# Soft-MoE slot weights: which matrix stays resident, row normalisation moved, expert start in quarters

### What does this kernel compute?

```python
# x: (4, 3584, 192); weight_gen: (4, 3584, 8, 7); float32
w = softmax(weight_gen, axis=-1)                        # per token and head, 7 taps
x = einsum('bshk,bskhg->bshg', w, windows_of_7(x))      # causal, zeros ahead of each sequence
x = x.reshape(14336, 192)
# soft MoE: 8 experts of 4 slots, F = 1024
logits = x @ phi                                        # (14336, 32)
d = softmax(logits, axis=0)                             # over all tokens
slot_in = (d.T @ x).reshape(8, 4, 192)
slot_out[e] = relu(slot_in[e] @ w1[e]) @ w2[e]
x = softmax(logits, axis=1) @ slot_out
# top-1 MoE over 8 experts, F = 1024
e_idx = argmax(x @ w_gate, axis=1)
out = gate * sigmoid(x @ w_output_gate)[e_idx] * (relu(x @ w1[e_idx]) @ w2[e_idx])
```

### Which lines change?

The slot MLP's w1 is resident for all eight experts (sw1); of its w2, two experts are loaded during the chunk loop (sw2a) and six after it, in two transfers (sw2b). The softmax rows are not divided any more: exp(logit) is split as it is, the gate logits are multiplied by the row's inverse sum, and the sum goes into the coefficient (gds). The expert's gs and w2s are made in quarters. The halo of the first chunk is zeroed whole on GpSimd and then loaded in eight transfers, four of them issued by ScalarE, behind the load of x. In the chunk loop the chunk maximum is taken behind the third product. Smaller: so is copied by ScalarE and VectorE in four copies each, with the fourfold repetition in the copy; the last block's output is stored in four parts.

```diff
@@ loads (sync)
+                    sp.dma_start(x_raw[:, 0, HALO * D:], x_d[:, 0:J * D]).then_inc(x_in[0], 16)
+                    sp.wait_ge(halo_set, 1)
+                    for b in range(nb):
+                        lo, hi = b * PB + 1, b * PB + 1 + HL
                         sp.dma_start(x_raw[lo:hi, 0, 0:HALO * D], x_d[lo - 1:hi - 1, (T - HALO) * D:T * D]).then_inc(halo_in, 16)
-                    sp.dma_start(x_raw[:, 0, HALO * D:], x_d[:, 0:J * D]).then_inc(x_in[0], 16)
...
-                for e in (2 * (c - 2), 2 * (c - 2) + 1):
-                    sp.dma_start(sw1a[:, e], sw1_d[:, e]).then_inc(sw1a_in, 16)
+                sp.dma_start(sw2a[:, c - 2], sw2_d[:, c - 2]).then_inc(sw2_in, 16)
...
-                sp.dma_start(sw2[:, bass.ds(c - 4, 1)], sw2_d[:, bass.ds(c - 4, 1)]).then_inc(sw2_in, 16)
+                sp.dma_start(sw1[:, bass.ds(c - 4, 1)], sw1_d[:, bass.ds(c - 4, 1)]).then_inc(sw1_in, 16)
...
-            sp.dma_start(sw1b[:, :, :, :], sw1_d[:, E // 2:E]).then_inc(sw1b_in, 16)
+            sp.dma_start(sw2b[:, 0:E // 2 - E2], sw2_d[:, E2:E // 2]).then_inc(sw2b_in[0], 16)
+            sp.dma_start(sw2b[:, E // 2 - E2:], sw2_d[:, E // 2:]).then_inc(sw2b_in[1], 16)
...
-            with sp.Fori(0, NBLK) as b:
+            with sp.Fori(0, NBLK - 1) as b:
                 store(b, 0)
-            sp.wait_ge(out_done, NBLK * 16)
+            for s in range(B):
+                t = (NBLK - 1) * B + s
+                sp.wait_ge(y_sb, t + 1)
+                sp.dma_start(out_d[:, t * D:(t + 1) * D], y_all[:, t * D:(t + 1) * D]).then_inc(out_done, 16)
+            sp.wait_ge(out_done, NOUT)
@@ gpsimd
-            nc.gpsimd.memset(x_raw[0:1, 0, 0:HALO * D], 0.0).then_inc(halo_set, 1)
+            nc.gpsimd.memset(x_raw[:, 0, 0:HALO * D], 0.0).then_inc(halo_set, 1)
...
-            nc.gpsimd.memset(x_raw[PB:PB + 1, 0, 0:HALO * D], 0.0).then_inc(halo_set, 1)
@@ scalar
+            act.wait_ge(halo_set, 1)
+            for b in range(nb):
+                lo, hi = b * PB + 1 + HL, (b + 1) * PB
+                nc.scalar.dma_start(x_raw[lo:hi, 0, 0:HALO * D], x_d[lo - 1:hi - 1, (T - HALO) * D:T * D]).then_inc(halo_in, 16)
...
+            for e in range(E // 2):
+                nc.scalar.copy(so[:, :, :, e * S:(e + 1) * S], so_view(0, e).unsqueeze(2).broadcast_to([DH, 2, B, S])).then_inc(so_sb, 1)
@@ tensor
 def down(g):
-                pe.wait_ge(sw2_in, 16 * E)
+                pe.wait_ge(sw2_in, 16 * E2)
+                pe.wait_ge(sw2b_in[g], 16)
...
+                def slot_weights(k):
+                    pe.wait_ge(w1e_in[k // 2], 16 * (n + 1))
+                    for a in range(2):
+                        mm = nc.tensor.matmul(p_y[k][:, 0:GW], so[:, a].rearrange("p r m -> p (r m)"),
+                                              w1e[:, a, k * GW:(k + 1) * GW], start=(a == 0), stop=(a == 1))
+                    mm.then_inc(gs_ps, 1)
+                slot_weights(0)
+                slot_weights(1)
+                pe.wait_ge(gs_lo, NG * n + 1)
                 hidden(0, 0, 0, n)
                 hidden(0, 0, 1, n)
-                if isinstance(n, int):
-                    keep_warm(2)
+                slot_weights(2)
+                slot_weights(3)
@@ vector
-                        dve.wait_ge(halo_set, 2)
-                        dve.wait_ge(halo_z, nb - 2)
+                        dve.wait_ge(halo_in, 2 * nb * 16)
...
-                def normed():
-                    dve.wait_ge(r_rec, q + 1)
-                    nc.vector.tensor_tensor(v, v, rrc[:, :].unsqueeze(2).broadcast_to([P, TQ, M]), ALU.mult).then_inc(r_c, 1)
...
+                if live(c):
+                    product(c, par, 2)
                 if live(c - 1):
                     chunk_max(c - 1)
                     new_max(c - 1, 1 - par)
-                if live(c):
-                    product(c, par, 2)
...
-            dve.wait_ge(halo_in, 32)
-            for b in range(2, nb):
-                nc.vector.memset(x_raw[b * PB:b * PB + 1, 0, 0:HALO * D], 0.0).then_inc(halo_z, 1)
```

More of the change, by code:

```diff
@@ L40 @@
 XB = JD // P
+E2 = 2
 BK = 512
@@ L45 @@
 NH = -(-B * D // BK)
+NG = 4
+GW = F // NG
 EPS = 1e-9
@@ L62, in mixed_experts @@
     PB = seq // T
-    HL = 16
+    NOUT = (NBLK - 1 + B) * 16
+    HL = PB // 2
     x_d = x.rearrange("b (q t) d -> (b q) (t d)", t=T)
@@ L134, in mixed_experts @@
         rmx = place("rmx", [P, 28])
-        rsm = place("rsm", [P, 28])
-        rrc = place("rrc", [P, 28])
+        rsm = place("rsm", [P, T])
+        rrc = place("rrc", [P, T])
+        gds = place("gds", [P, B])
         ogs = place("ogs", [P, T, E])
@@ L171, in mixed_experts @@
         r3 = max(r3, o, r3a + 2 * D * 4)
-        sw2, o = at("sw2", r3, [P, E, FC, D])
-        sw1a, o = at("sw1a", o, [DH, E // 2, 2, F])
+        sw1, o = at("sw1", r3, [DH, E, 2, F])
+        sw2a, o = at("sw2a", o, [P, E2, FC, D])
         w_exp, o = at("w_exp", o, [P, 2, J * H * KS])
@@ L214, in mixed_experts @@
             sem(n) for n in ("cm_sb", "nm_sb", "al_sb", "dT_sb", "dT_ps", "dx_sb", "s_ps", "s_sb"))
-        sw2_in = sem("sw2_in")
-        sw1a_in, sw1b_in = sem("sw1a_in"), sem("sw1b_in")
+        sw1_in, sw2_in = sem("sw1_in"), sem("sw2_in")
+        sw2b_in = [sem("sw2b_in0"), sem("sw2b_in1")]
         part_set, nq_sb, nq_ps, nt_sb, nt_ps, lag_sb, lag_ex, rg_sb = (
@@ L222, in mixed_experts @@
                              "ys_ps", "ys_sb", "so_ps", "so_sb"))
-        r_max, r_sub, r_exp, r_sum, r_rec, r_c, r_hi, r_lo = (
-            sem(n) for n in ("r_max", "r_sub", "r_exp", "r_sum", "r_rec", "r_c", "r_hi", "r_lo"))
+        r_max, r_sub, r_exp, r_sum, r_rec, r_hi, r_lo = (
+            sem(n) for n in ("r_max", "r_sub", "r_exp", "r_sum", "r_rec", "r_hi", "r_lo"))
         gg_ps, gg_hi, gg_lo = sem("gg_ps"), sem("gg_hi"), sem("gg_lo")
         ct_tok, ct_ps, ct_sb = sem("ct_tok"), sem("ct_ps"), sem("ct_sb")
-        g_ps, g_sb, g_max, g_sh, g_ex, g_v, g_vm, g_oh, g_den, g_o1, g_dd, g_rd, g_og, g_cm, g_coef = (
-            sem("g_" + n) for n in ("ps", "sb", "max", "sh", "ex", "v", "vm", "oh", "den", "o1", "dd", "rd", "og",
+        g_ps, g_sb, g_max, g_sh, g_ex, g_v, g_vm, g_oh, g_den, g_o1, g_ds, g_dd, g_rd, g_og, g_cm, g_coef = (
+            sem("g_" + n) for n in ("ps", "sb", "max", "sh", "ex", "v", "vm", "oh", "den", "o1", "ds", "dd", "rd", "og",
                                     "cm", "coef"))
@@ L234, in mixed_experts @@
         gs_ps, gs_hi, gs_lo = (sem(n) for n in ("gs_ps", "gs_hi", "gs_lo"))
-        w2_hi = [sem("w2_hi0"), sem("w2_hi1")]
-        w2_lo = [sem("w2_lo0"), sem("w2_lo1")]
+        w2_hi = [sem(f"w2_hi{k}") for k in range(NG)]
+        w2_lo = [sem(f"w2_lo{k}") for k in range(NG)]
         h_ps, hi_sb, lo_sb = (sem(n) for n in ("h_ps", "hi_sb", "lo_sb"))
@@ L241, in mixed_experts @@
         out_done = sem("out_done")
+        ys_sb2, so_sb2 = sem("ys_sb2"), sem("so_sb2")
         block = ctx.enter_context(nc.Block())
@@ L251, in final, with so_view @@
             return isinstance(c, int) and c == C - 1
+        def so_view(g, q):
+            v = bank[g][0:DH, 0:2 * P].rearrange("p (a x) -> p a x", a=2)
+            e = (E // 2) * g + q
+            return v[:, :, q * M + e * S:q * M + (e + 1) * S]
         def drain(c):
@@ L322, in _ @@
             sp.wait_ge(x_ps, NB * C)
-            sp.dma_start(sw1b[:, :, :, :], sw1_d[:, E // 2:E]).then_inc(sw1b_in, 16)
+            sp.dma_start(sw2b[:, 0:E // 2 - E2], sw2_d[:, E2:E // 2]).then_inc(sw2b_in[0], 16)
+            sp.dma_start(sw2b[:, E // 2 - E2:], sw2_d[:, E // 2:]).then_inc(sw2b_in[1], 16)
             def load_expert(e, n):
-                wait_for(sp, gs_ps, 2 * n)
-                wait_for(sp, w2_lo[0], n)
-                wait_for(sp, w2_lo[1], n)
+                wait_for(sp, gs_ps, NG * n)
+                for k in range(NG):
+                    wait_for(sp, w2_lo[k], n)
                 for k in range(2):
@@ L436, in w2_cut @@
             def w2_cut(n):
[L438 to L443, removed]
+                for k in range(1, NG):
+                    v = slice(k * FC // NG, (k + 1) * FC // NG)
+                    pool.wait_ge(w2_hi[k], n + 1)
+                    nc.gpsimd.tensor_tensor(w2s[:, v, D:2 * D], w2e[:, v, :], w2s[:, v, 0:D].bitcast(F32),
+                                            ALU.subtract).then_inc(w2_lo[k], 1)
+            row_cut(0)
+            row_cut(1)
             pool.wait_ge(r_lo, 1)
@@ L447, in _ @@
             copy_block(1, 1, 0)
+            row_cut(2)
             row_cut(3)
@@ L479, in row_hi @@
             def row_hi(q):
-                act.wait_ge(r_c, q + 1)
+                act.wait_ge(r_exp, q + 1)
                 v = slice(q * TQ, (q + 1) * TQ)
@@ L549, in hT_evac @@
                 nc.scalar.copy(h_sT[:, g, k * BK:(k + 1) * BK], bank[4 + k][:, :]).then_inc(hT_sb, 1)
+            row_hi(0)
+            relu_rows(0, 0)
             row_exp(2)
+            relu_rows(0, 1)
             row_hi(1)
```

(102 more changed lines are left out.)

42 lines of the change are left out of this document (14 added, 28 removed).

### What does the profiler show before the change?

One profiled execution on the slowest core, in us unless ns is written; L12 is line 12 of the kernel. 1 busy time (PEld: TensorE's weight loads), 2 busy tenths in 40 slices (PEclk: granted clock), 3 DMA queues, 4 the chain that ended last, 5 costly groups with the idle time before them and its releaser, 6 DMA issues.

```text
span 572.7 us, 13032 instructions
## 1 busy us (share of the span) xinstructions
PE 539.9 (94%) x4232; PEld 493.6 (86%) x4232; DVE 441.8 (77%) x927; ACT 290.4 (51%) x674; POOL 169.2 (30%) x104
## 2 busy tenths in 40 slices
PE   1999999999999889999999999999999999999995
PEld 1888888888888537699999999999999999999994
DVE  6789999989998671477777777777777777777775
ACT  2143443443443543455655566555665556555662
POOL 5958877888873033200000000000000000000000
PEclk9999999999999979999999999999999999999999
DMA  7469545566320720300010001000010000100010
GB/s 244 155 185 268 176 168 178 209 221 218 122 97 2 164 59 12 99 29 29 29 55 27 27 27 48 35 27 27 27 55 27 27 27 27 55 27 27 27 52 34
DMA packets 20521, 48.04 MB, mean 84 GB/s; under 512 B 2064, under 2 KB 13072, under 8 KB 18831
## 3 DMA queue, kind: packets, MB, share of 16 engines
q1 hardware_dynamic: 20494, 47.71, 25.2%
HBM read 36.69 MB, written 11.01 MB: 83 GB/s over the span
## 4 chain that ended last, share of the span: by engine, by line
PE 74%; DVE 11%; issue 7%; DMA 4%; ACT 3%; POOL 0%; DVEq 0%; SPq 0%; ACTq 0%; POOLq 0%
PE bank L893 29%; PE bank L895 14%; PE bank L882 10%; PE bank L671 8%; DVE prod L992 5%; DMA sw1b<-in_moe_w 3%; PE bank L713 3%; PE bank L855 2%; PE bank L873 2%; PE bank L720 2%; DVE bank L966 1%; ACT xcT L490 1%; DVE bank L970 1%; PE bank L739 1%; PE bank L807 1%
## 5 line engine op out<-in xcount | busy, mean ns | idle before, releaser
L893 PE MATMUL bank<-w2s,h_hi 128*128 128x384 f32 x896 | 266.1, 353 | 0.0
L895 PE MATMUL bank<-w2s,h_lo 128*128 128x192 f32 x896 | 224.3, 250 | 0.0
L1251 DVE SCALAR_TENSOR_TENSOR h_lo<-bank,h_hi 128x512 fp32r<-128x512 f32 x224 | 154.9, 692 | 49.7 <-ACT h_hi L620 44.4
L620 ACT ACTIVATE h_hi<-bank 128x512 fp32r<-128x512 f32 x224 | 135.0, 603 | 98.4 <-PE bank L882 95.1
L895 PEld LDWEIGHTS bank<-w2s,h_lo 128*128 128x128 f32 x896 | 170.4, 190 | 9.2
L893 PEld LDWEIGHTS bank<-w2s,h_hi 128*128 128x128 f32 x896 | 168.9, 189 | 0.1
L671 PE MATMUL bank<-ident,prod 128*128 128x128 f32 x1020 | 121.2, 274 | 4.9 <-DVE prod L992 4.8
L671 PEld LDWEIGHTS bank<-ident,prod 128*128 128x128 f32 x1020 | 111.9, 141 | 13.1 <-DVE prod L992 8.5
L992 DVE TENSOR_TENSOR prod<-x_raw,bank 128x1536 f32<-128x1536 f32 x70 | 121.0, 1746 | 0.3 <-DVE x_raw L1125 0.2
L426 POOL COPY c_tok<-c_hl 128x512 f32 (+1 forms) x28 | 17.1, 614 | 269.4 <-PE bank L855 266.1
L882 PE MATMUL bank<-cT,gs 128*128 128x512 f32 x224 | 94.6, 423 | 0.1
(11 more groups left out here) (132 smaller groups left out, 445.3 us busy)
## 6 DMA issues: line engine op xcount, KB each, us to landing
x_raw<-in_x SPq DMA_DIRECT2D x13, 1344.0 KB, 5.7
out<-y_all SPq DMA_DIRECT2D x28, 384.0 KB, 2.3
sw<-in_moe_w SPq DMA_DIRECT2D x8, 768.0 KB, 7.5
w_raw<-in_weight_gen SPq DMA_DIRECT2D x14, 224.0 KB, 7.4
sw1a<-in_moe_w SPq DMA_DIRECT2D x4, 768.0 KB, 10.7
sw1b<-in_moe_w SPq DMA_DIRECT2D x1, 3072.0 KB, 17.0
x_raw<-in_x SPq DMA_DIRECT2D x1, 768.0 KB, 6.9
w1e<-in_moe_w SPq DMA_DIRECT2D x2, 384.0 KB, 4.2
```

The costliest lines, as they stand in the source:

```text
L620: nc.scalar.activation(h_hi[:, fc % 4, :], p_h[fc % 2][:, :], ACT.Relu).then_inc(hi_sb, 1)
L893: nc.tensor.matmul(p_y[s][:, 0:2 * D], h_hi[:, fc % 4, s * P:(s + 1) * P], w2s[:, fc, :], start=(fc == 0), stop=False)
L895: mm = nc.tensor.matmul(p_y[s][:, D:2 * D], h_lo[:, fc % 4, s * P:(s + 1) * P], w2s[:, fc, 0:D], start=False, stop=(fc == FC - 1))
L1251: nc.vector.scalar_tensor_tensor(h_lo[:, fc % 4, :], p_h[fc % 2][:, :], 0.0, h_hi[:, fc % 4, :].bitcast(F32), ALU.max, ALU.subtract).then_ ...
```

### What were the times without the change?

| what | before |
|---|---|
| time, median of 3 runs | 574.28 us |
| profiled execution, its time | 574.55 us |
| profiled execution, span | 572.7 us |
| TensorE busy | 539.9 us (94%) |
| VectorE busy | 441.8 us (77%) |
| ScalarE busy | 290.4 us (51%) |
| GpSimd busy | 169.2 us (30%) |
| mean granted TensorE clock | 0.992 of full |
| read from HBM / written | 36.69 MB / 11.01 MB |

### What was predicted before the run?

TensorE, busy 94% of the span, was taken as the bound, with gains only before 275 us. Terms 5.4 + 4.2 + 1.4 + 0.8 + 0.3 + 0.7 = 12.8 us gave 561.5 us, range 557.5 to 567.0 us.

### Did it help?

The kernel now needs 3.1% less time.

The changed kernel takes 556.75 us (median of 4 runs, 555.59 to 557.21) against 574.49 us before; the ratio is 0.969, 95% interval 0.966 to 0.972. The profiled execution took 555.0 us of span, against 572.7 us.

The account below looks back on a forecast made before the run.

Parts of the forecast that it names:

- Chunk loop: Chunk loop: third product put ahead breaks the ring of DVE's logT wait and TensorE's products wait; 0.35 us for 12 chunks, 4.2 us.
- The row normalisation that goes is off the path: Softmax rows: the dropped normalisation was said to be off the path and got no term in the sum.
- Slot MLP: Slot MLP: with all w1 resident, ups run without the 2.6 us wait, at full clock; down(1) starts about 211.8 us; 5.4 us.
- The part on the load: Late load of six experts' w2, 4.72 MB, replacing w1's: its last part is wanted only at down(1); costs next to nothing.
- case for a slower kernel: w2 load at about 120 GB/s lands near 228 us, down(1) 11 us later, loop gives nothing: about 582 us; slower, chance 0.03.
- two landing times: Late w2 load: lands at about 212.5 us at 213 GB/s, or about 206 us at 307 GB/s.
- Start: Kernel start: the two halo memsets on DVE go, but the x load lands at about 9 us; 1.4 us.
- Gate and expert start: After the slot MLP: split so copies give 0.3 us, the quartered expert start 0.8 us.
- Last stores: Kernel end: four smaller last stores give 0.7 us.

### Why was the prediction right in direction and short by 4.75 us?

The forecast was 561.5 us, 12.8 us below the 574.28 us before. The time fell from 574.5 to 556.75 us. The largest single cause is the place of the chunk maximum: put back in the changed kernel it gave 564.46 us, moved alone in the kernel before it gave 566.99 us, so 7.6 to 7.7 us of the 17.7 us. The second is the slot MLP: with residency of w1 and ScalarE's h_sT copies ahead of two row copies, and nothing else changed, the kernel took 569.78 us against 574.86 us, 5.1 us. The third is the place of ScalarE's first row copy, about 1.6 us. These three make about 14.3 us. The rest lies at the start, the gate, the expert's start and the last stores; it is read off the timelines (1.80, 0.37, 0.70 and 0.16 us), and no run isolates it.

Names used below: a row copy is ScalarE's copy of a quarter of the softmax rows into c_hl, GpSimd's row subtraction takes the low half of the same quarter, s_inT holds the transposed slot inputs that the up products read, and h_sT the transposed hidden values that the down products read.

**Chunk loop, forecast 4.2 us, measured 7.65 us: the step that failed most, by size.** The forecast saw rightly that VectorE's wait for logT and TensorE's wait for products are one ring, which the new place of the maximum breaks. It then priced the ring at 0.35 us for each of 12 chunks. The only row behind that price was TensorE's matmul wait, 4.5 us in ten waits or 0.45 us a chunk, and no reason was given for going below it. Of the 4.9 us by which the whole forecast fell short, 3.45 us lie here. The ring can be read in the kernel before, in its chain of waits over one chunk (start us, us, what):

```profile
109.32 1.66 DVE prod L992
...
111.02 2.84 PE bank L671 x24
113.86 0.79 PE bank L739 x16
114.65 1.10 PE bank L713 x16
...
115.78 0.38 ACT logT L506
...
116.19 0.44 DVE bank L997
```

The fifth product ends, TensorE runs 24 transposes, the slot sums and the logits, ScalarE copies logT, VectorE takes the maximum and only then the next products. The row that had the right price is that of TensorE's weight loads in the kernel before, 60 to 180 us:

```profile
PEld bank L671 <- DVE prod L992: 7.2, 11, 0.8
```

7.2 us in eleven waits is 0.65 us a chunk, and the spacing of the maxima fell by 0.66 us, from 12.31 to 11.65 us. The busy times show where the matmul rows hid the difference (the same window of both kernels, before first; length, matmul busy, weight-load busy):

```profile
60.00:170.00 110.00, 105.73 (x1076) 93.06 (x1075) 102.28 (x117) 46.94 (x116) 89.68 (x37) 1.00 0.52 180
60.00:170.00 110.00, 109.69 (x1144) 98.00 (x1142) 107.86 (x123) 49.46 (x121) 93.68 (x38) 1.00 0.56 177
```

At 12.31 and 11.65 us a chunk that is 11.83 us of matmul records for one chunk before and 11.62 us after, though a chunk's work is the same: 0.21 us of the stall lay inside records that count as busy. With the 0.45 us of gaps it makes 0.66 us. The weight loads have 10.41 and 10.38 us a chunk, so nothing hides in them. Here the gap in the matmul row was thus a lower bound. The Trainium skill, on its page "Perfetto Trace Analysis", section "Identifying the Most-Contended Engine", says that the busy share of matmuls is a poor measure of how close TensorE is to its limit, because matmuls are pipelined, and that the busy share of weight loads is to be used; it does not speak of the price of a stall. The trace agrees on which row to trust: 0.65 us from the load rows, 0.45 us from the matmul rows, 0.66 us measured.

**"The row normalisation that goes is off the path": a term put at nothing that was worth 1.47 us.** The division on VectorE was itself not urgent. But ScalarE's first row copy waited for it, and behind that copy, in ScalarE's program, stood the copy of s_inT that the first up product needs. In the kernel before (timeline):

```profile
198.25 0.94 ACT L483 CAST c_hl<-logit 128x896 fp32r<-128x896 f32 x1 [3.05 <-DVE logit L1065]
199.09 0.20 ACT L541 COPY s_inT<-bank 96x64 f32<-96x64 f32 x1
...
199.26 3.05 POOL L433 TENSOR_TENSOR c_hl<-logit,c_hl 128x896 fp32r<-128x896 f32 x1 [20.81 <-ACT c_hl L483]
199.34 0.16 PEld L807 LDWEIGHTS bank<-sw1a,s_inT 96*32 96x32 f32 x8 [1.81 <-ACT s_inT L541]
199.35 3.64 PE L807 MATMUL bank<-sw1a,s_inT 96*32 96x512 f32 x32 [1.40 <-ACT s_inT L541]
...
201.37 0.98 DVE L1056 TENSOR_SCALAR rsm<-rsm 128x28 f32<-128x28 f32 x1
```

The row copy waited 3.05 us; s_inT, ready on TensorE at 197.3 us, was copied at 199.09 us. In the changed kernel s_inT goes first:

```profile
188.43 0.16 PEld L819 LDWEIGHTS bank<-sw,s_inT 96*32 96x32 f32 x8 [0.33 <-ACT s_inT L561]
```

The idle time of the weight loads gives the price here too: 1.81 less 0.33 is 1.48 us, the matmul row shows 1.40 us, and the distance from the last slot sums to the first up product fell from 10.93 to 9.46 us. With the division and the old place of that row copy both put back, the changed kernel took 558.35 us and the old distance to the first up product returned; with the division alone put back it took 556.77 us, and the distance was 9.45 us. So the order is what pays; the distances show it, while the intervals of the times overlap. Whether dropping the division with the old order would have done as well was not run.

**Slot MLP, forecast 5.4 us for the residency, measured 5.72 us: right in sum, wrong in cause, so in part luck.** The forecast took away the wait for the late half of w1 and the half clock behind it, and let the second down product follow at once. Residency alone took 573.73 us, a gain that the runs cannot tell from none. The wait for w1 had hidden another: ScalarE's copies of h_sT behind a row copy behind the last division, 3.2 us of TensorE idle and then a product at half clock (4.27 instead of 2.81 us, granted clock 0.74 in that window). Only with the h_sT copies moved ahead, which the change does as well, did the time fall to 569.78 us. The forecast did not follow what would end last next. The part on the load held: its second part of w2 landed 16.1 us behind its issue at 179.55 us, 5 us before the product that needs it, and the 120 GB/s on which the forecast's case for a slower kernel rested never came near (369 GB/s). No row gave the 120 GB/s. The forecast's two landing times, 212.5 and 206 us, lie 2 us behind what 4.72 MB at its 213 and 307 GB/s give from 188.57 us on (210.7 and 203.9 us); it changed nothing.

A part of this gain is TensorE's clock, and it comes and goes in the kernel before. In the profiled execution the granted clock is at its lower level from about 205 to 212 us, behind the wait for w1, and otherwise only at the very end. In 24 further executions of that kernel the time goes with the mean granted clock: 571.15 to 571.90 us in the five at 0.996 or 0.997, 574.07 to 575.99 us in the fourteen at 0.991 or 0.992, 577.45 and 577.51 us in the two at 0.987. The changed kernel has 0.996 in all four. Against those five (median 571.28 us), the change is worth 14.5 us instead of 17.7 us, and residency with the copies moved ahead (0.996 to 0.998) 1.5 us instead of 5.1 us. None of the five was profiled, so that it is the stretch behind 205 us which runs at full clock in them is inferred.

**Start, forecast 1.4 us, measured 1.80 us.** VectorE's two memsets of the halo went, and its first product now waits for the load of x, until 8.82 us. This start moves between profiles by up to 1 us: the first chunk maximum starts at 27.88 to 28.93 us in those of the four kernels with the new halo loads and at 29.77 to 30.44 us in those of the four with the old ones; the means differ by 1.65 us. No run isolated it.

**Gate and expert start, forecast 0.3 and 0.8 us, measured 0.37 and 0.70 us.** From the gs product to the first product with w2s the change, which makes gs and w2s in quarters, saves 1.15 us; 0.45 us are lost ahead of it, where one small VectorE operation (gsh, the gate's logits less their maximum) took 0.68 us instead of 0.19 us beside GpSimd's row subtraction, which now still runs at that point (to 208.85 us).

**Last stores, forecast 0.7 us, measured 0.16 us.** The last block is now stored in four parts. Their four issues take 1.80 us together on the one queue, 0.45 us each. The last row is ready at 549.88 us, the last issue can begin only at about 550.35 us (549.00 plus three times 0.45). That most of the shorter transfer is eaten by the queue of issues is an estimate from these times; no run stored the last block whole.

### What carries over to other kernels?

Price a stall of TensorE by the idle time of its weight loads, or better by the length of the loop's period around the ring, not by the gaps between matmul records; at two places of this kernel the loads' idle time gave the measured gain within 0.01 us and the matmul gaps gave less. An operation off the path is not harmless: look in the program of each engine that reads it for what stands behind the reader; a copy that waits for slow side work holds every urgent copy after it. Here moving the copy paid 1.5 us with the side work still done, and dropping the side work then added nothing. Before crediting a removed wait with its whole length, follow the next-latest chain to the same product; here it gave back nearly all of it. And look at the granted clock of every execution of the kernel before: a wait that sometimes ends in a stretch at half clock and sometimes does not is worth two different amounts.

### What did the runs show of the hardware?

VectorE and GpSimd held each other up. In the kernel before, adding a constant to a 128x28 tile took 0.98 us at 201.37 us, ending 0.04 us after GpSimd's subtraction (199.26 plus 3.05 us, both in the timeline above), and without GpSimd beside it:

```profile
210.46 0.18 DVE L1056 TENSOR_SCALAR rsm<-rsm 128x28 f32<-128x28 f32 x1
...
221.36 2.08 POOL L433 TENSOR_TENSOR c_hl<-logit,c_hl 128x896 fp32r<-128x896 f32 x1
```

0.18 us. GpSimd's subtraction in turn took 3.05 us beside VectorE's work and 2.08 us with VectorE idle (at 221.36 us). With residency alone the last division took 2.49 us instead of 1.09 us beside GpSimd's subtraction from 210.09 to 212.19 us. VectorE's reductions over 128x896 kept their 1.08 us beside GpSimd (at 200.25 us in the kernel before). The Trainium skill describes this on its page "SBUF — State Buffer", section "SBUF: two separate sides", as an exclusive lock on a shared port pair, held for a whole instruction and wanted by VectorE's fast modes and by its operations with two SBUF inputs; the trace agrees for the division, which has two. The added constant has one SBUF input, and the trace does not show whether it runs in a fast mode.

The late load of 96 partitions in rows of 4,096 bytes (w1) ran at 213 GB/s in the kernel before, that of 128 partitions in rows of 768 bytes (w2) at 369 GB/s in the changed one and at 316 to 330 GB/s in the kernel before with residency alone, all with the DMA engines' busy share above 1.0. Whether the partitions or the rows make the difference was not tried.
